# Counting radix digits with the masks stationary instead of the experts' one-hots, and one digit closed a step sooner

## The chip, the cores and the metric

One core of a Trainium2 chip. The metric is the device time of one execution in microseconds; lower is better. The engines are TensorE (PE, with its weight loads PEld), VectorE (DVE), ScalarE (ACT), GpSimd (POOL) and SyncE (SP), each with its own queue in order; they wait for each other through semaphores.

## The reference

Three stages on 3072 tokens of 512 features:

```python
# 1. retention attention, B=4, H=8, S=768, D=64
state = gamma * state + k_t v_t^T ;  y_t = scale * q_t state       # x = y as (3072, 512)
# 2. a mixture with E=8 experts, each takes exactly cap = 384 tokens
logits = x @ w_gate
order = np.argsort(-logits.flatten())
for idx in order:
    tok, e = idx // E, idx % E
    if assigned[tok] >= 0 or counts[e] >= cap: continue
    assigned[tok] = e; counts[e] += 1
x[mask_e] -> relu(x @ w1[e]) @ w2[e]                                # 512 -> 1024 -> 512
# 3. a dense layer pair on every token
h = x @ w_in ; g = where(h > 0, h, exp(min(h, 0)) - 1) ; out = g @ w_out   # 512 -> 2048 -> 512
```

The greedy assignment is what the routing part must reproduce: it finds, eight times, the next expert to be full and the 384 tokens that it gets.

## The kernel before

**Stages.** The attention runs over 24 tiles of 128 tokens (0 to about 112 us) and leaves the gate logits in `lg` ([128, 24 tiles, 8 experts]) and the rows x in DRAM. Then come eight slots, one for each expert. A slot gathers its 384 token rows, and runs them through that expert's two layers and the dense pair as 24 steps: steps 0 to 7 (N1 = 8) are tiles of the expert's hidden layer, steps 8 to 23 are tiles of the dense hidden layer. Each step i has `up` (12 matmuls of 384 columns, L578 to L580) and, two steps later, `down` (12 of 384 columns L592 to L594, or 9 of 512 columns L602 to L604). fp32 values are split in high and low parts, so each product is three matmuls. The first slot's routing stands alone on the path; the routing of slot j+1 runs inside slot j, in a loop over seven slots.

**Routing.** A stage looks for the largest threshold at which some expert has at least CAP = 384 candidates, among keys of 32 bits cut into eight digits of 4 bits. `stand` holds for each token a one-hot of its best free expert, `rest` the key with the digits so far taken off. For a digit:

- `masks` (L937, VectorE) compares `rest` with the thresholds 1 to 15: `mask` is [128, 24 tiles, 15].
- `count_wide` (L524, TensorE) multiplies `stand` by `mask` for the 24 tiles. It takes 12 tiles at a time: the one-hots of 16 tiles (16 x 8 = 128 columns) are stationary, the masks of 12 tiles (180 columns) move. The products of a tile's one-hots with another tile's masks come out too, and are thrown away.
- `pred_wide` (VectorE) takes the blocks of the same tile with the table `tile_of` (`own`, L962), adds them up (L965), and places each row under its own expert with `expert_of` (`tally_e`, L966).
- `spread_wide` (L530, TensorE) sums `tally_e` over the partitions with ones.
- `pick_wide` (VectorE) takes the largest expert's count (L973), counts the thresholds that reach CAP (L974 and the read of its accumulator), and takes the digit off `rest` (L975); if another digit follows, it writes the masks.

After the eighth digit `finish_a1` counts each expert's candidates that remain (L985, L988 into `cnt_eb`), TensorE sums them (`totals`, L535), and `finish_a2`, `finish_a3` name the expert and its members.

**Order.** It is written out by hand. In steps 2 to 7 TensorE's queue is count, up, spread, down; `slot` on VectorE runs `pred_wide` ahead of a step's own work and `pick_wide` beside it. The seventh and eighth digits lie in the steps around N1: count n+7 comes behind up(N1+1), spread n+7 behind down(N1) in step N1+2, `totals` behind down(N1+1) in step N1+3. A dense step on VectorE is `beside()`, then the ELU's addition (L1090, waits for ScalarE's exp, L806), then the low part of the hidden tile (L1095, waits for ScalarE's rounding). ScalarE, after that rounding, rounds a tile of w_out (`wb0h`, `wb1h`), and GpSimd makes its low part (L1312), which `down` waits for.

In the first slot's routing the same digits are taken with narrow matmuls (`count`, L512: 24 matmuls, one for each tile), and the masks are written in halves.

Of the kernel before, what the change touches and what calls it, by code (L numbers as in the profile page):

```python
# [18 lines left out]
BF16 = mybir.dt.bfloat16  # L19
# [3 lines left out]
ALU = mybir.AluOpType  # L23
# [2 lines left out]

P = 128
DIGITS = 8
NT = 15
GROUPS = 4  # L30
SLOT_LINKS = 73
CLOCK = 448
# [2 lines left out]
def shape_tables(B, H, S, D, E):  # L35

    tiles = B * S // P
    gamma = 1.0 - 2.0 ** (-5.0 - np.arange(H, dtype=np.float64))
    s = np.arange(P)
    scale = 1.0 / np.sqrt(D)  # L40
    lag = s[None, :] - s[:, None]
    by_half = np.r_[0:H:2, 1:H:2]
    decay = np.where(lag[:, None, :] >= 0, gamma[None, :, None] ** np.maximum(lag, 0)[:, None, :], 0.0) * scale
    head = 2 * np.arange(H // 2)[None, :] + (s[:, None] >= D)
    chunks = P * np.arange(S // P)
    q_decay = gamma[head][:, None, :, None] ** (chunks[None, 1:, None, None] + s - S / 2.0) * scale
    k_decay = gamma ** (S / 2.0 - chunks[None, :, None] - s[:, None, None])
    ones = np.ones((P, 1))
    parts = {
        "ident": np.eye(P),  # L50
        "digit": ones * np.arange(1, NT + 1)[None, :],
        "prio": ones * (E - np.arange(E))[None, :],
        "eidx": ones * np.arange(E)[None, :],
        "token": (np.arange(tiles)[None, :] * P + s[:, None] - tiles * P // 2),
        "iota": ones * (s[None, :] + 1),
        "lower": (s[:, None] < s[None, :]) * 1.0,

        "tile_of": (s[:, None] // E == np.arange(12)[None, :]) * 1.0,
        "expert_of": (s[:, None] % E == np.arange(E)[None, :]) * 1.0,

        "decay": decay[:, by_half].reshape(P, -1),
        "k_decay": k_decay.reshape(P, -1),
        "q_decay": q_decay.reshape(P, -1),
    }
    cols, at = {}, 0
    for name, a in parts.items():
        cols[name] = (at, at + a.shape[1])
        at += a.shape[1]
    return np.concatenate(list(parts.values()), axis=1).astype(np.float32), cols
# [24 lines left out]
def build(nc, dims, qk, kv, w_gate, w1, w2, w_in, w_out, consts, out, cols):  # L94
# [13 lines left out]
    STEPS = N1 + N2  # L108
    TPG = TILES // GROUPS
    HALF = TILES // 2  # L110
    SET = TILES // 2
    ROWS = P // E
    FIRST = (3, 5)
    assert CPB - 2 == N2 // B and D == 64 and H * D == DM == 512 and N1 == 8 and N2 == 16 and TB == 3 and TILES % 2 == 0

    x_rows = nc.dram_tensor("x_rows", [N, DM], F32, kind="Internal").ap()

    with ExitStack() as ctx:
        def sb(name, shape, dt=F32):
            return ctx.enter_context(nc.sbuf_tensor("sb_" + name, shape, dt))  # L120
# [61 lines left out]
        best = sb("best", [P, TILES])  # L182
        pick3 = sb("pick3", [P, TILES, E])
        pick1 = sb("pick1", [P, TILES])
        stand = sb("stand", [P, HALF + ROWS, E], BF16)
        free = sb("free", [P, TILES])
        key_s = sb("key_s", [P, TILES], I32)
        key = sb("key", [P, TILES], I32)
# [3 lines left out]
        rest = sb("rest", [P, TILES])  # L192
        mask = sb("mask", [P, TILES, NT], BF16)
        full = sb("full", [E, NT], BF16)
        own = sb("own", [P, SET, NT])
        tally_e = sb("tally_e", [P, E, NT], F16)
        ones_h = sb("ones_h", [P, P], F16)
        most = sb("most", [P, NT])
# [76 lines left out]

            eng.sem_inc(passed, 1)

        COUNTS = slice(128, 128 + SET * NT)
        SUMS = slice(320, 320 + E * NT)
        TALLY = slice(448, 448 + NT)  # L280

        block = ctx.enter_context(nc.Block())

# [120 lines left out]
        def _(pe):  # L404
# [116 lines left out]
            def count_wide(n):  # L521
                pe.wait_ge(mask_ok, n + 1)
                for z in range(0, TILES, SET):
                    last = mm(bank[6][:, COUNTS], stand[:, z:z + ROWS, :].rearrange("p c e -> p (c e)"),  # L524
                              mask[:, z:z + SET, :].rearrange("p c t -> p (c t)"), start=(z == 0), stop=(z == TILES - SET))
                last.then_inc(cnt_done, 1)

            def spread_wide(n):
# [325 lines left out]
        def _(dve):  # L854
# [104 lines left out]
            def pred_wide(n):  # L959

                dve.wait_ge(cnt_done, n + 1)
                link(vec.tensor_tensor(own[:, :, :], bank[6][:, COUNTS].rearrange("p (c t) -> p c t", c=SET),  # L962
                                       const("tile_of").unsqueeze(2).broadcast_to([P, SET, NT]), ALU.mult))
                tally = bank[6][:, TALLY]
                link(vec.tensor_reduce(tally, own[:, :, :].rearrange("p c t -> p t c"), AX, ALU.add))  # L965
                vec.tensor_tensor(tally_e[:, :, :], tally.unsqueeze(1).broadcast_to([P, E, NT]),  # L966
                                  const("expert_of").unsqueeze(2).broadcast_to([P, E, NT]),
                                  ALU.mult).then_inc(full_ok, 1)

            def pick_wide(n, again=True):  # L970
# [11 lines left out]

            def finish_a1(s):

                link(vec.scalar_tensor_tensor(out=pick3[:, :, :], in0=bc_e(rest[:, :]), scalar=0.0, in1=stand[:, 0:TILES, :],  # L985
                                              op0=ALU.is_ge, op1=ALU.mult))
                with nc.allow_low_precision(reason="a row's count is at most TILES, exact in bf16"):
                    vec.tensor_reduce(cnt_eb[:, :], pick3[:, :, :].rearrange("p t e -> p e t"), AX, ALU.add).then_inc(cnte_ok, 1)  # L988
# [7 lines left out]
                link(vec.tensor_scalar(closing[:, :], fill[:, :], fill_max[:, 0:1], None, ALU.is_equal))  # L996

            def finish_a3(s):
                link(vec.tensor_tensor(pick3[:, :, :], stand[:, 0:TILES, :], row_e(closing[:, :]), ALU.mult))
                link(vec.tensor_reduce(member[:, :], pick3[:, :, :], AX, ALU.add))  # L1000
                vec.scalar_tensor_tensor(out=above[:, :], in0=rest[:, :], scalar=0.0, in1=member[:, :], op0=ALU.is_gt, op1=ALU.mult)
                link(vec.scalar_tensor_tensor(out=tied[:, :], in0=rest[:, :], scalar=0.0, in1=member[:, :], op0=ALU.is_equal, op1=ALU.mult))
                vec.tensor_tensor_scan(run_above, above[:, :], zeros[:, :], 0.0, ALU.add, ALU.add)
                vec.tensor_tensor_scan(run_tied, tied[:, :], zeros[:, :], 0.0, ALU.add, ALU.add).then_inc(row_ok, 1)
                link(vec.tensor_tensor(e_sum[:, :], closing[:, :], const("eidx"), ALU.mult))
                link(vec.tensor_reduce(e_val[:, :], e_sum[:, :], AX, ALU.add))
                vec.tensor_copy(e_int[:, :], e_val[:, :]).then_inc(e_ok, 1)
# [96 lines left out]
            def slot(j, more):  # L1104
# [19 lines left out]
                def current():  # L1124
# [3 lines left out]
                before = {STEPS - 2: lambda: split_slot(j + 1, 0), STEPS - 1: lambda: split_slot(j + 1, 2)}  # L1128
                beside = {N1: lambda: pick_wide(n + 6),
                          N1 + 1: lambda: pred_wide(n + 7),  # L1130
                          N1 + 3: lambda: (pick_wide(n + 7, again=False), finish_a1(j + 1), current()),
                          N1 + 4: lambda: (finish_a2(j + 1), finish_a3(j + 1)),
                          N1 + 6: lambda: (finish_b(j + 1), finish_b2(j + 1)),
                          N1 + 7: lambda: (onehots(j + 1, 0), onehots(j + 1, 1)),
# [25 lines left out]
            for n in range(TILES):  # L1160
# [16 lines left out]
                if n == 1:  # L1177
                    dve.wait_ge(c_ld, 16)
                    vec.memset(ones_b[:, :], 1.0)
                    vec.memset(ones_h[:, :], 1.0)  # L1180
                    vec.memset(stand[:, TILES:, :], 0.0)
                    vec.memset(free[:, :], 1.0)
                    vec.tensor_copy(iota_first, const("iota").unsqueeze(2).broadcast_to([P, P, TPG]))
                    link(vec.tensor_copy(lower_b[:, :], const("lower")))
# [193 lines left out]
```

## Time and profile before

| | |
|---|---|
| median of 3 runs | 1013.9 us (1013.56 to 1015.0) |
| the profiled execution | 1013.09 us, span 1011.3 us |
| TensorE busy | 980.2 us, 97% of the span, 6652 matmuls |
| VectorE, ScalarE, GpSimd busy | 62%, 52%, 37% |
| mean granted TensorE clock | 0.98 |
| counts in the seven looped slots | 56, of 2 matmuls each |

Times are microseconds from the span's start unless marked ns. A line number (L524) is that of the kernel. A matmul's time in the profile runs to the end of its results; matmuls overlap, so what one costs the array is read from the distance of starts. "[0.28 <-DVE sb_cnt_eb L988]" is idle time ahead of an instruction and who ended it.

### The profile page before, as it was taken

To read this page: it belongs to the slowest core of one execution; us is meant where nothing else is said; L and a number is where in the kernel's file an instruction comes from. 1 tells how busy PE (TensorE), PEld (TensorE's weight loads), DVE (VectorE), ACT (ScalarE), POOL (GpSimd) and SP (SyncE) were. 2 spreads that over 40 slices of the span, in tenths; PEclk is the share of its full clock that TensorE was granted. 3 is DMA by queue.
4 is the path that set the end of the run, shared out by engine and by line. 5 is a ranking of instruction groups with operands and counts; after the bars stand their busy time and mean duration, and the time that the engine had idled before them with its cause. 6 is when DMAs were issued, how large, how long until landed. Compare 5 with 4: busy or idle time off the path is not lost.

```text
span 1011.3 us, 18994 instructions
## 1 busy us (share of the span) xinstructions
PE 980.2 (97%) x6652; PEld 881.6 (87%) x6652; DVE 630.8 (62%) x1555; ACT 522.8 (52%) x1065; POOL 375.0 (37%) x305
## 2 busy tenths in 40 slices
PE   7999788999999999999999999999999999999997
PEld 5888657988998889889998999899988998899996
DVE  4766765677566757675767666766677566742322
ACT  3666523455535563656355644555455535563653
POOL 3666112234432433343423342344234432434332
PEclk9999968999999999999999999999999999999999
DMA  9888458041002300050004000410041002300000
GB/s 331 298 325 290 147 194 285 1 158 41 32 0 86 111 0 31 7 190 0 31 0 175 22 31 0 166 31 31 0 165 32 31 0 90 107 0 33 1 1 32
DMA packets 34023, 88.63 MB, mean 88 GB/s; under 512 B 3392, under 2 KB 5056, under 8 KB 33984
## 3 DMA queue, kind: packets, MB, share of 16 engines
q1 hardware_dynamic: 26688, 69.23, 19.2%
q0 software_dynamic: 3840, 12.59, 3.9%
q10 hardware_dynamic: 3456, 6.29, 1.7%
q8 instruction: 25, 0.41, 0.2%
q14 instruction: 14, 0.11, 0.0%
HBM read 75.51 MB, written 12.58 MB: 87 GB/s over the span
## 4 chain that ended last, share of the span: by engine, by line
PE 78%; DVE 6%; issue 4%; DMA 4%; ACT 3%; POOL 3%; SPq 0%; POOLq 0%; DVEq 0%; ACTq 0%
PE bank L578 12%; PE bank L580 12%; PE bank L579 12%; PE bank L604 8%; PE bank L603 8%; PE bank L602 8%; PE bank L592 5%; PE bank L594 4%; PE bank L593 4%; DMA sb_kv_in<-in_kv 2%; POOL sb_q_dec L1258 1%; DVE bank L1090 1%; POOL sb_k_dec L1249 1%; PE bank L559 1%; DMA x_rows<-sb_scores 1%
## 5 line engine op out<-in xcount | busy, mean ns | idle before, releaser
L578 PE MATMUL bank<-sb_yTh,sb_w_in_h 128*128 128x384 f32 x512 | 176.9, 346 | 0.0
L580 PE MATMUL bank<-sb_yTh,sb_w_in_l 128*128 128x384 f32 x512 | 172.3, 337 | 0.0
L579 PE MATMUL bank<-sb_yTl,sb_w_in_h 128*128 128x384 f32 x512 | 171.9, 336 | 0.0
L1312 POOL TENSOR_TENSOR sb_wb1l<-sb_w_out_raw,sb_wb1h 128x512 fp32r<-128x512 f32 x63 | 86.6, 1374 | 190.5 <-ACT sb_wb1h L703 190.4
L1312 POOL TENSOR_TENSOR sb_wb0l<-sb_w_out_raw,sb_wb0h 128x512 fp32r<-128x512 f32 x64 | 89.8, 1403 | 163.0 <-ACT sb_wb0h L703 163.0
L1090 DVE SCALAR_TENSOR_TENSOR bank<-bank,sb_h_pos 128x384 f32<-128x384 f32 x128 | 72.1, 563 | 93.1 <-ACT bank L806 90.8
L802 ACT ACTIVATE sb_h_neg<-bank 128x384 f32<-128x384 f32 x128 | 62.7, 490 | 77.5 <-PE bank L580 76.4
L578 PEld LDWEIGHTS bank<-sb_yTh,sb_w_in_h 128*128 128x128 f32 x512 | 96.4, 188 | 2.5
L579 PEld LDWEIGHTS bank<-sb_yTl,sb_w_in_h 128*128 128x128 f32 x512 | 96.3, 188 | 2.4
L580 PEld LDWEIGHTS bank<-sb_yTh,sb_w_in_l 128*128 128x128 f32 x512 | 96.1, 188 | 0.0
L1312 POOL TENSOR_TENSOR sb_wb1l<-sb_w_raw,sb_wb1h 128x512 fp32r<-128x512 f32 x32 | 41.1, 1286 | 94.0 <-ACT sb_wb1h L703 94.0
L1312 POOL TENSOR_TENSOR sb_wb0l<-sb_w_raw,sb_wb0h 128x512 fp32r<-128x512 f32 x32 | 41.2, 1287 | 81.3 <-ACT sb_wb0h L703 81.2
L806 ACT ACTIVATE bank<-sb_h_neg 128x384 f32<-128x384 f32 x128 | 63.5, 496 | 4.0
L803 ACT ACTIVATE sb_h_pos<-bank 128x384 f32<-128x384 f32 x128 | 62.7, 490 | 0.0
L703 ACT ACTIVATE sb_wb0h<-sb_w_out_raw 128x512 fp32r<-128x512 f32 x64 | 40.0, 625 | 13.3 <-PE bank L594 13.3
L578 PE MATMUL bank<-sb_xTh,sb_wa0h 128*128 128x384 f32 x128 | 45.7, 357 | 0.9 <-DVE sb_xTl L1155 0.9
L578 PE MATMUL bank<-sb_xTh,sb_wa1h 128*128 128x384 f32 x128 | 45.2, 353 | 0.0
L703 ACT ACTIVATE sb_hid2h<-bank 128x384 fp32r<-128x384 f32 x48 | 23.6, 491 | 39.5 <-DVE bank L1090 39.0
L580 PE MATMUL bank<-sb_xTh,sb_wa0l 128*128 128x384 f32 x128 | 43.9, 343 | 0.0
L579 PE MATMUL bank<-sb_xTl,sb_wa0h 128*128 128x384 f32 x128 | 43.8, 342 | 0.0
L579 PE MATMUL bank<-sb_xTl,sb_wa1h 128*128 128x384 f32 x128 | 43.5, 340 | 0.0
L580 PE MATMUL bank<-sb_xTh,sb_wa1l 128*128 128x384 f32 x128 | 43.4, 339 | 0.0
(275 smaller groups left out, 2620.3 us busy)
## 6 DMA issues: line engine op xcount, KB each, us to landing
sb_w_raw<-in_moe_w SPq DMA_DIRECT2D x14, 2048.0 KB, 10.5
sb_qk_in<-in_qk SPq DMA_DIRECT2D x24, 512.0 KB, 5.0
sb_kv_in<-in_kv SPq DMA_DIRECT2D x24, 512.0 KB, 5.6
x_rows<-sb_scores ACTq DMA_DIRECT2D x24, 256.0 KB, 2.1
sb_w_in_raw<-in_w_in SPq DMA_DIRECT2D x16, 256.0 KB, 5.3
sb_w_out_raw<-in_w_out SPq DMA_DIRECT2D x16, 256.0 KB, 9.2
sb_w_raw<-in_moe_w SPq DMA_DIRECT2D x4, 768.0 KB, 7.3
sb_tables<-in_consts SPq DMA_DIRECT2D x5, 256.0 KB, 7.5
```

Of the source, the lines that this page charges most:

```text
L578: mm(o, high[:, j, :], a[0][:, j, :], start=(j == 0), stop=False)
L579: mm(o, high[:, j, :], a[1][:, j, :], start=False, stop=False)
L580: last = mm(o, low[:, j, :], a[0][:, j, :], start=False, stop=(j == KT - 1))
L602: mm(o, hid[i % 3][0][:, a], wb[r][0][:, :], start=(i == N1), stop=False)
L603: mm(o, hid[i % 3][0][:, a], wb[r][1][:, :], start=False, stop=False)
L604: last = mm(o, hid[i % 3][1][:, a], wb[r][0][:, :], start=False, stop=(i == STEPS - 1))
L703: return nc.scalar.activation(o, i, ACT.Copy)
L802: nc.scalar.activation(h_neg[i % 2][:, :], h, ACT.Relu, scale=-1.0).then_inc(neg_ok, 1)
L803: nc.scalar.activation(h_pos[i % 2][:, :], h, ACT.Relu).then_inc(neg_ok, 1)
L806: nc.scalar.activation(h, h_neg[i % 2][:, :], ACT.Exp, scale=-1.0).then_inc(exp_ok, 1)
L1090: vec.scalar_tensor_tensor(out=h, in0=h, scalar=1.0, in1=h_pos[i % 2][:, :], op0=ALU.subtract, op1=ALU.add).then_inc(elu_ok, 1)
L1312: gp.tensor_tensor(wb[i % 2][1][:, :], raw, wb[i % 2][0][:, :].bitcast(F32), ALU.subtract).then_inc(wb_lo, 1)
```

## The change

NT goes from 15 to 16: there is a sixteenth threshold, which no key reaches by itself. With it the masks of eight tiles are 8 x 16 = 128 columns, and they become the stationary operand; the one-hots of the same eight tiles, 64 columns, move. A count is three matmuls instead of two. The result has a row for each tile and threshold and a column for each tile and expert, so `own` is [8 tiles, 8 experts], the sum leaves 8 values, and `tally_e` spreads them with `digit_of` in place of `expert_of`. `stand` loses its padding. Beside this, the `pick_wide` of the eighth digit moves from the `beside` of step N1+3 to that of step N1+2.

```diff
-NT = 15
+NT = 16
...
-        "tile_of": (s[:, None] // E == np.arange(12)[None, :]) * 1.0,
-        "expert_of": (s[:, None] % E == np.arange(E)[None, :]) * 1.0,
+        "tile_of": (s[:, None] // NT == np.arange(P // NT)[None, :]) * 1.0,
+        "digit_of": (s[:, None] % NT == np.arange(NT)[None, :]) * 1.0,
...
-    SET = TILES // 2
-    ROWS = P // E
+    SET = P // NT
...
-        stand = sb("stand", [P, HALF + ROWS, E], BF16)
+        stand = sb("stand", [P, TILES, E], BF16)
...
-        own = sb("own", [P, SET, NT])
+        own = sb("own", [P, SET, E])
...
-        COUNTS = slice(128, 128 + SET * NT)
+        COUNTS = slice(128, 128 + SET * E)
         SUMS = slice(320, 320 + E * NT)
-        TALLY = slice(448, 448 + NT)
+        TALLY = slice(448, 448 + E)
...
                 for z in range(0, TILES, SET):
-                    last = mm(bank[6][:, COUNTS], stand[:, z:z + ROWS, :].rearrange("p c e -> p (c e)"),
-                              mask[:, z:z + SET, :].rearrange("p c t -> p (c t)"), start=(z == 0), stop=(z == TILES - SET))
+                    last = mm(bank[6][:, COUNTS], mask[:, z:z + SET, :].rearrange("p c t -> p (c t)"),
+                              stand[:, z:z + SET, :].rearrange("p c e -> p (c e)"), start=(z == 0), stop=(z == TILES - SET))
...
-                link(vec.tensor_tensor(own[:, :, :], bank[6][:, COUNTS].rearrange("p (c t) -> p c t", c=SET),
-                                       const("tile_of").unsqueeze(2).broadcast_to([P, SET, NT]), ALU.mult))
+                link(vec.tensor_tensor(own[:, :, :], bank[6][:, COUNTS].rearrange("p (c e) -> p c e", c=SET),
+                                       const("tile_of").unsqueeze(2).broadcast_to([P, SET, E]), ALU.mult))
                 tally = bank[6][:, TALLY]
-                link(vec.tensor_reduce(tally, own[:, :, :].rearrange("p c t -> p t c"), AX, ALU.add))
-                vec.tensor_tensor(tally_e[:, :, :], tally.unsqueeze(1).broadcast_to([P, E, NT]),
-                                  const("expert_of").unsqueeze(2).broadcast_to([P, E, NT]),
+                link(vec.tensor_reduce(tally, own[:, :, :].rearrange("p c e -> p e c"), AX, ALU.add))
+                vec.tensor_tensor(tally_e[:, :, :], tally.unsqueeze(2).broadcast_to([P, E, NT]),
+                                  const("digit_of").unsqueeze(1).broadcast_to([P, E, NT]),
                                   ALU.mult).then_inc(full_ok, 1)
...
                 beside = {N1: lambda: pick_wide(n + 6),
                           N1 + 1: lambda: pred_wide(n + 7),
-                          N1 + 3: lambda: (pick_wide(n + 7, again=False), finish_a1(j + 1), current()),
+                          N1 + 2: lambda: pick_wide(n + 7, again=False),
+                          N1 + 3: lambda: (finish_a1(j + 1), current()),
...
-                    vec.memset(stand[:, TILES:, :], 0.0)
```

## Rows read from the trace of the kernel before

**Rows 1.** Windows: us, busy us of each engine, granted clock, DMA share, GB/s.
```profile
156.00:163.00 7.00, 6.17 (x21) 6.20 (x22) 3.16 (x6) 2.70 (x7) 0.34 (x1) 0.54 0.96 321
480.00:586.00 106.00, 105.72 (x592) 95.80 (x591) 71.49 (x174) 55.53 (x114) 38.52 (x31) 1.00 0.16 54
```

**Rows 2.** TensorE's timeline around a count: start, us, engine, line, operation.
```profile
501.06 0.34 PE L594 MATMUL bank<-sb_hid0h,sb_wb1l 128*128 128x384 f32 x1
501.24 0.33 PE L524 MATMUL bank<-sb_mask,sb_stand 128*128 128x180 bf16 x2
...
501.62 0.34 PE L579 MATMUL bank<-sb_xTl,sb_wa0h 128*128 128x384 f32 x1
```

**Rows 3.** TensorE's timeline around the spread of the same digit.
```profile
503.56 0.23 PE L530 MATMUL bank<-sb_tally_e,sb_ones_h 128*128 128x120 f16 x1
...
503.86 0.34 PE L593 MATMUL bank<-sb_hid1l,sb_wb0h 128*128 128x384 f32 x1
```

**Rows 4.** TensorE's timeline around the totals, in step N1+3 of the same slot.
```profile
527.51 0.40 PE L604 MATMUL bank<-sb_wb1h,sb_hid0l 128*128 128x512 f32 x1
528.18 0.18 PE L535 MATMUL bank<-sb_cnt_eb,sb_ones_b 128*128 128x8 bf16 x1 [0.28 <-DVE sb_cnt_eb L988]
528.22 0.43 PE L578 MATMUL bank<-sb_yTh,sb_w_in_h 128*128 128x384 f32 x1
528.49 0.34 PE L579 MATMUL bank<-sb_yTl,sb_w_in_h 128*128 128x384 f32 x1
```

**Rows 5.** Waits of the weight loads: us in total, times, longest us.
```profile
PEld bank L535 <- DVE sb_cnt_eb L988: 5.0, 7, 0.7
```

**Rows 6.** VectorE's timeline in steps N1+2 and N1+3.
```profile
524.17 0.57 DVE L1090 SCALAR_TENSOR_TENSOR bank<-bank,sb_h_pos 128x384 f32<-128x384 f32 x1 [1.25 <-ACT bank L806]
525.29 0.56 DVE L1095 TENSOR_TENSOR sb_hid1l<-bank,sb_hid1h 128x384 fp32r<-128x384 f32 x1 [0.56 <-ACT sb_hid1h L703]
525.77 0.27 DVE L973 TENSOR_REDUCE sb_most<-bank 128x15 f32<-128x120 f32 x1
...
526.29 0.90 DVE L975 TENSOR_SCALAR sb_rest<-sb_rest,sb_n_digit 128x24 f32<-128x24 f32 x1
527.22 0.36 DVE L985 SCALAR_TENSOR_TENSOR sb_pick<-sb_rest,sb_stand 128x192 f32<-128x192 f32 x1
527.61 0.52 DVE L988 TENSOR_REDUCE sb_cnt_eb<-sb_pick 128x8 bf16<-128x192 f32 x1
```

**Rows 7.** Timelines of ScalarE and GpSimd in the same steps.
```profile
525.16 0.62 ACT L703 ACTIVATE sb_wb0h<-sb_w_out_raw 128x512 fp32r<-128x512 f32 x1
...
522.93 1.29 POOL L1312 TENSOR_TENSOR sb_wb1l<-sb_w_out_raw,sb_wb1h 128x512 fp32r<-128x512 f32 x1 [8.09 <-ACT sb_wb1h L703]
525.86 1.29 POOL L1312 TENSOR_TENSOR sb_wb0l<-sb_w_out_raw,sb_wb0h 128x512 fp32r<-128x512 f32 x1 [1.64 <-ACT sb_wb0h L703]
```

**Rows 8.** Timelines of VectorE and GpSimd in step N1+7.
```profile
542.40 0.95 DVE L1059 TENSOR_TENSOR sb_onehot<-sb_consts,sb_row_in 128x768 f16<-128x768 f32 x1
...
542.49 2.01 POOL L1312 TENSOR_TENSOR sb_wb0l<-sb_w_out_raw,sb_wb0h 128x512 fp32r<-128x512 f32 x1 [3.29 <-ACT sb_wb0h L703]
```

**Rows 9.** Groups by line and form: busy us, mean ns, idle us before them.
```profile
L937 DVE TENSOR_TENSOR sb_mask<-sb_rest,sb_consts 128x360 bf16<-128x360 f32 x57 | 30.3, 532 | 1.7
L965 DVE TENSOR_REDUCE bank<-sb_own 128x15 f32<-128x180 f32 x56 | 27.3, 488 | 1.9
L962 DVE TENSOR_TENSOR sb_own<-bank,sb_consts 128x180 f32<-128x180 f32 x56 | 19.1, 341 | 7.5 <-PE bank L524 7.5
L524 PEld LDWEIGHTS bank<-sb_mask,sb_stand 128*128 128x128 bf16 x112 | 6.6, 99 | 9.5 <-issue 9.5
```

**Rows 10.** TensorE's timeline: the index matmuls of a slot.
```profile
545.21 0.47 PE L548 MATMUL bank<-sb_payload,sb_onehot 128*128 128x3 f16 x12
```

**Rows 11.** TensorE's timeline at the first spread of the first slot.
```profile
165.78 0.34 PE L580 MATMUL bank<-sb_xTh,sb_wa0l 128*128 128x384 f32 x1
166.71 0.23 PE L530 MATMUL bank<-sb_tally_e,sb_ones_h 128*128 128x120 f16 x1 [0.59 <-DVE sb_tally_e L966]
```

More of the change, by code:

```diff
@@ L110, in build @@
     HALF = TILES // 2
-    SET = TILES // 2
-    ROWS = P // E
+    SET = P // NT
     FIRST = (3, 5)
-    assert CPB - 2 == N2 // B and D == 64 and H * D == DM == 512 and N1 == 8 and N2 == 16 and TB == 3 and TILES % 2 == 0
+    assert CPB - 2 == N2 // B and D == 64 and H * D == DM == 512 and N1 == 8 and N2 == 16 and TB == 3 and TILES % SET == 0
     x_rows = nc.dram_tensor("x_rows", [N, DM], F32, kind="Internal").ap()
@@ L983, in finish_a1 @@
             def finish_a1(s):
-                link(vec.scalar_tensor_tensor(out=pick3[:, :, :], in0=bc_e(rest[:, :]), scalar=0.0, in1=stand[:, 0:TILES, :],
+                link(vec.scalar_tensor_tensor(out=pick3[:, :, :], in0=bc_e(rest[:, :]), scalar=0.0, in1=stand[:, :, :],
                                               op0=ALU.is_ge, op1=ALU.mult))
@@ L998, in finish_a3 @@
             def finish_a3(s):
-                link(vec.tensor_tensor(pick3[:, :, :], stand[:, 0:TILES, :], row_e(closing[:, :]), ALU.mult))
+                link(vec.tensor_tensor(pick3[:, :, :], stand[:, :, :], row_e(closing[:, :]), ALU.mult))
                 link(vec.tensor_reduce(member[:, :], pick3[:, :, :], AX, ALU.add))
```

## The prediction

> **What bounds the kernel now.** I read the windows first. Between 163 and 905 us the kernel goes seven times through one expert's slot, and in such a stretch TensorE is busy 105.72 of 106.00 us at full granted clock, while VectorE has 71.5 and GpSimd 38.5 [rows 1]. So a slot costs what TensorE's queue costs. Work on VectorE is free there as long as nobody on TensorE waits for it, and to price the change I need the array time of each small matmul and the places where the array waits. The timeline of TensorE gives both. A matmul of 384 columns is followed by the next one after 0.175 us (L594 to L524), one of 512 columns, in proportion, after 0.23. Around a count the starts of L594 and L579 are 0.56 apart, where two plain matmuls would have taken 0.35: a count costs 0.21 [rows 2]. From a spread to the second matmul behind it are 0.30, where one plain matmul takes 0.175: 0.13, with no wait in front [rows 3]. The totals stand differently: L604 is through at 527.51 + 0.23 = 527.74 and L535 starts at 528.18. The array stood for 0.44, released by cnt_eb from VectorE's L988 [rows 4]. The waits list seven such waits [rows 5]. These 7 x 0.44 = 3.1 us are all that the steady slots lose to routing, beside the small matmuls themselves. No other place in the seven slots has an array wait near this size, except the first spread, at 166.71 [rows 11].
>
> **Why cnt_eb is late.** VectorE's queue in that step is: L1095 at 525.29, then the last pick (L973 525.77, L974, L975 526.29), then L985 527.22 and L988 527.61, over at 528.13 [rows 6]. L975 took 0.90 us. GpSimd's L1312 ran from 525.86 to 527.15 [rows 7], and L975 ended at 527.19: it stood until GpSimd was through. So the pick costs 1.45 us where it stands.
>
> **The step that is moved.** The last pick (L973, L974 with the read of its accumulator, L975; no DMA) goes one step up, to before the ELU addition L1090 of step N1+2. It now waits for the spread, at the same place in TensorE's queue as before. Back from 527.74 over nine matmuls of 512 and twelve of 384 columns and the spread's own 0.13 that is 523.42. About 0.23 for the matmul's result [rows 3] and 0.03 to hand over: L973 starts near 523.68, L975 0.52 later at 524.20 (the distance of L973 and L975 in rows 6), and it ends by 524.47 if it takes what L973 takes. GpSimd's instruction before it ends at 524.22 [rows 7], and it starts after L1090 of step N1+1, which comes some 0.3 earlier by the shorter prediction of the digit (below): no collision, or one of 0.02. Queued behind the pick is L1090, which ran at 524.17 and now starts at about 524.50, 0.33 later. Behind L1090 are ScalarE's rounding and wb0h (525.16, now 525.49), GpSimd's L1312 behind that, and L1095 (525.29, now 525.62). TensorE wants all of these in down(N1+2), which comes after the twelve matmuls of up(N1+4): 528.22 + 12 x 0.175 = 530.3. L1095 is over at 526.2 and L1312 by 527.7, so more than 2 us of cover remain. If that cover were gone, the price would be the 0.33 x 7 = 2.3 us.
>
> L985 then follows L1095 by 0.48 (as L973 did): 526.10. L988 follows by 0.39 and ends at 527.01, 0.7 before TensorE reaches 527.74. The delicate point is GpSimd. Its L1312 follows wb0h: 525.49 + 0.62 + 0.08 = 526.19, 0.09 after L985 starts. Both hang on the same ScalarE copy, so this distance is fixed. The trace has the same neighbourhood later in the slot: L1059 starts behind L1095 at 542.40 and takes 0.95, L1312 comes at 542.49 and takes 2.01 instead of 1.29 [rows 8]. There VectorE came first and GpSimd waited. I take this order for L985. The Trainium skill ("SBUF — State Buffer", Who interferes with whom) states it as an exclusive lock that whoever issues first holds for the whole instruction, for VectorE instructions with two SBUF inputs, and that a tensor_reduce never contends; by that rule too L985 goes through and L988 is not touched, and the opposite order is the rival below. The small copy L1126 behind L988 may wait for GpSimd until 527.6. It holds up only L1090 of step N1+3, to 527.65; before, that one ran behind L988, near 528.1, against TensorE's next up at 528.22; now the up starts at 527.78, so the distance is as before.
>
> So the stall goes whole: **-3.1 us**. Bounds: 0, and -3.1.
>
> **The counts.** Seven slots of eight counts, 56. Each had two matmuls of 180 columns and gets three of 64. What does one more short matmul cost? A count differs from a spread by one leading matmul of 180 columns: 0.21 - 0.13 = 0.08. The last small matmul costs no columns: a spread of 120 columns costs 0.13, and the totals of 8 cost 528.49 - 528.18 - 0.175 = 0.135 [rows 3, 4]. There the next fp32 weight load is what takes the time. So three matmuls cost 0.13 + 2x. By columns x = 64/180 x 0.08 = 0.03. The floor is twelve index matmuls, three columns wide with 128 stationary columns of f16, in 0.47 us. Less 0.17 for the tail of the last that is 0.027 each, weight loads included [rows 10]. The nearest row from above is the 0.08 of 180 columns; beyond it stands the weight load's own 0.099 [rows 9], which would be paid if none were hidden. In rows 10 they are hidden, behind even fewer columns, so I take 0.03, near the floor: a count costs 0.19, **56 x -0.02 = -1.2 us**. Bounds: x = 0.027 gives -1.5, x = 0.08 gives +4.5, x = 0.099 gives +6.6. The Trainium skill ("TensorE: Matmul & The Clock Gate", Back-to-back issue gap) gives a sustained spacing of about 81 ns for load and matmul pairs of 128 columns; as an estimate from that page the sum of this part would be +4.6 instead of -1.2. The spread grows from 120 to 128 columns, all behind the weight load: 0.
>
> **VectorE's other terms.** L937 takes 0.532 for 360 elements, L962 0.341 for 180 [rows 9]: 1.06 ns an element and 0.15 fixed. L962 falls to 64 elements (-0.12). L965 takes 0.488 for 180, that is 1.9 ns an element beyond the fixed part; with 64 it falls to 0.27 (-0.22). L966, L973 and L974 grow by under 0.01 each, the mask of 384 by 0.025. In 55 of 56 digits the matmuls between count and spread cover this chain (no idle before L530 [rows 3]), and it is worth nothing. The first is not covered: TensorE is free at 165.96 and the spread starts at 166.71 [rows 11]. The chain there is 0.33 shorter: **-0.3 us**, bounds 0 and -0.35. In the first stage (114 to 142 us) the digits' masks stand bare between pick and count: 24 more elements over both halves, 0.025, times eight: **+0.2 us**. The constants' table and the dropped memset lie in the attention part, hidden behind its loads.
>
> **Sum.** -3.1 - 1.2 - 0.3 + 0.2 = -4.4 us. The profiled execution took 1013.09 (span 1011.3), so it would be 1008.7. The median shown is 1013.9, 0.8 above; the forecast for a median is **1009.5 us**, 0.43% faster.
>
> **Rivals.** (1) GpSimd gets in ahead of L985. For it speaks that the gap is 0.09 us, and that L975 was caught in just this way. Against it, that the gap is fixed and in rows 8 falls to VectorE. Then L985 ends near 527.75, L988 near 528.28, the totals start at 528.33: a stall of 0.6 instead of 0.44, +1.1 in place of -3.1. Sum -0.2: 1013.7, and the move does not do what it is said to do. (2) The short matmul costs some 0.055, halfway: counts +1.7, sum -1.5: 1012.4. For it: no row has 64 columns of bf16. (3) The skill's spacing holds as a mechanism here: each pair of weight load and matmul costs what the 180-column one costs in rows 2, 0.08 whatever its columns. Counts +4.5, sum +1.3: 1015.2. Against it is rows 10. (4) The other side: the masks' weight loads are not hidden at all, since the masks were written just before, 0.099 each. Counts +6.6, sum +3.4: 1017.3, slower. It decides from x = 0.087 on, where the counts' loss passes 5.2. For it: the stationary operand is now one that VectorE has just written, which no count had before. Against it: the one-hots of L548 were as fresh, and their loads were hidden at 0.027 [rows 10]. (5) The clock: from 156 to 163 us the granted clock is 0.54 [rows 1], that is mostly 1.2 GHz, after TensorE had waited for the gather. The first stage now takes 0.2 longer, and the stretch at the low level can fall otherwise; 7 us of it cost up to 3.2 us, either way.
>
> **Numbers.** Forecast 0.72, its own range 1008.0 to 1011.0. Rival (1) 0.08, (2) 0.09, (3) 0.04, (4) 0.04, (5) toward slower 0.03. Range 1007.9 to 1012.8: it holds the forecast and (2); (1), (3), (4), (5) stay out. Within 0.2% (2 us, what can be told from no change) fall (1), (3) and most of (5); (4) is slower. Faster 0.8, same 0.13, slower 0.07.
>
> **What would show it.** Right: L535 starts 0.23 us after the L604 before it, with no wait; L975 takes 0.24 everywhere, also in step N1+2; L985 0.36 and L1312 behind it some 1.55; L594 to L579 around a count 0.535; the slot shorter by 0.6 us; the spread near 166.4. Wrong: L985 of about 1.6 us; more than 0.56 around a count; an idle array before L602 of down(N1+2), which would mean that the later ELU is not covered.

## The result and the profile after

The changed kernel took 1007.93 us (median of 7, 1003.01 to 1009.37) against 1013.56 us (median of 7, 1012.99 to 1015.25): a ratio of 0.9942 with a 95% interval of 0.9925 to 0.9959. The profiled execution took 1008.85 us with a span of 1007.0, against 1013.09 and 1011.3. The forecast for a median was 1009.5, so the gain came out larger than forecast: 1007.93 lies at the lower edge of the range (1007.9), and below the forecast's own range (1008.0). The ratio applied to 1013.56 gives 1007.7, just under the edge. Four executions of the kernel before that were disturbed (1073 to 5354 us) are left out of all means and ratios of this document.

What the forecast's steps speak of is seen in five views. The lines of the changed kernel are one lower than those of before. First, TensorE's timeline around a count (start, us, engine, line, operation), for [rows 2]:

```profile
503.76 0.34 PE L593 MATMUL bank<-sb_hid1h,sb_wb0l 128*128 128x384 f32 x1
503.94 0.26 PE L523 MATMUL bank<-sb_stand,sb_mask 128*128 128x64 bf16 x3
504.04 0.42 PE L577 MATMUL bank<-sb_xTh,sb_wa1h 128*128 128x384 f32 x1
504.30 0.33 PE L578 MATMUL bank<-sb_xTl,sb_wa1h 128*128 128x384 f32 x1
```

From L593 to L578 it is 0.54 us where it was 0.56. Taken from the nanoseconds of all 56 counts, a count costs 0.186 instead of 0.209; the spread still costs 0.127. Second, the totals, for [rows 4]:

```profile
525.59 0.40 PE L603 MATMUL bank<-sb_wb1h,sb_hid0l 128*128 128x512 f32 x1
525.83 0.18 PE L534 MATMUL bank<-sb_cnt_eb,sb_ones_b 128*128 128x8 bf16 x1
525.87 0.42 PE L577 MATMUL bank<-sb_yTh,sb_w_in_h 128*128 128x384 f32 x1
```

L534 follows L603 by 0.24, with no idle time noted, and the entry of [rows 5] has gone from the waits. Third and fourth, the timelines of VectorE and of GpSimd in the same steps, for [rows 6, 7]:

```profile
521.77 0.29 DVE L972 TENSOR_REDUCE sb_most<-bank 128x16 f32<-128x128 f32 x1 [1.00 <-PE bank L529]
...
522.32 0.24 DVE L974 TENSOR_SCALAR sb_rest<-sb_rest,sb_n_digit 128x24 f32<-128x24 f32 x1
522.68 0.57 DVE L1089 SCALAR_TENSOR_TENSOR bank<-bank,sb_h_pos 128x384 f32<-128x384 f32 x1
523.80 0.56 DVE L1094 TENSOR_TENSOR sb_hid1l<-bank,sb_hid1h 128x384 fp32r<-128x384 f32 x1 [0.56 <-ACT sb_hid1h L702]
524.27 0.35 DVE L984 SCALAR_TENSOR_TENSOR sb_pick<-sb_rest,sb_stand 128x192 f32<-128x192 f32 x1
524.66 0.54 DVE L987 TENSOR_REDUCE sb_cnt_eb<-sb_pick 128x8 bf16<-128x192 f32 x1
525.13 0.68 DVE L1125 COPY sb_idx_cur<-sb_idx_next 128x3 uint32<-128x3 uint32 x1
525.72 0.55 DVE L1089 SCALAR_TENSOR_TENSOR bank<-bank,sb_h_pos 128x384 f32<-128x384 f32 x1
```

```profile
520.78 1.28 POOL L1311 TENSOR_TENSOR sb_wb1l<-sb_w_out_raw,sb_wb1h 128x512 fp32r<-128x512 f32 x1 [7.84 <-ACT sb_wb1h L702]
524.37 1.42 POOL L1311 TENSOR_TENSOR sb_wb0l<-sb_w_out_raw,sb_wb0h 128x512 fp32r<-128x512 f32 x1 [2.30 <-ACT sb_wb0h L702]
```

The pick's L974 now takes 0.24 instead of 0.90. L984 starts 0.10 ahead of GpSimd's L1311 and takes its 0.35; L1311 is the one that waits and takes 1.42 instead of 1.29. L987 ends at 525.20, about 0.6 ahead of L534. The small copy L1125 behind it is caught by L1311 (0.68 instead of 0.15), and nobody waits for it.

Last, the first spread of the first slot, for [rows 11]:

```profile
166.22 0.34 PE L579 MATMUL bank<-sb_xTh,sb_wa0l 128*128 128x384 f32 x1
166.90 0.23 PE L529 MATMUL bank<-sb_tally_e,sb_ones_h 128*128 128x128 f16 x1 [0.34 <-DVE sb_tally_e L965]
```

TensorE waits 0.50 here (166.90 - 166.22 - 0.175), where it waited 0.75.

**Two parts of the kernel, two kinds of time.** The last matmul starts at 1003.68 us in the trace of before and at 999.43 after, so from the first spread to the last matmul it is 1003.68 - 166.71 = 836.97 against 999.43 - 166.90 = 832.53: 4.44 us less. This stretch repeats to 0.1 us (832.53, 832.42 and 832.41 in three traces of the changed kernel), and so the experiments are read from it. What lies ahead of the first spread (attention, first routing, gather, first expert tiles) does not repeat. The table gives, for each trace of this study, the start of the first `up`, of the first spread, the stretch from there to the last matmul, and a steady slot (the fifth distance between the first spreads of two slots). `count_twice`, `late_finish` and `later_finish` were executed once each, and all that is said of them is read from that one trace.

```
                     first up   first spread   spread to last   steady slot
before                156.83      166.71          836.97          106.07
changed               158.06      166.90          832.53          105.44
again                 154.05      161.06          832.42          105.41
again_2               156.93      166.38          832.41          105.41
move_only             154.55      161.89          833.92          105.62
counts_only           159.73      169.29          833.96          105.64
table_width           161.20      171.31          837.07          106.13
first_spread          160.91      170.19          832.28          105.45
count_twice           157.76      166.36          836.44          106.05
late_finish           156.20      164.79          832.49          105.41
later_finish          153.25      161.85          837.08          106.10
```

### The profile page after: what moved, and what is told of

It reads as the page before. It is cut to its first block, busy times and chain, and to the rows that moved or that the text cites. A ratio compares the mean times of both kernels' runs of the same rounds, so it can differ in the third digit from the quotient of the medians.

```text
span 1007.0 us, 19106 instructions
## 1 busy us (share of the span) xinstructions
PE 975.7 (97%) x6708; PEld 879.4 (87%) x6708; DVE 614.8 (61%) x1554; ACT 522.4 (52%) x1065; POOL 376.8 (37%) x305
## 4 chain that ended last, share of the span: by engine, by line
PE 88%; DMA 3%; issue 3%; POOL 2%; DVE 2%; ACT 1%; POOLq 0%; SPq 0%; DVEq 0%; ACTq 0%
PE bank L577 14%; PE bank L579 13%; PE bank L578 13%; PE bank L603 9%; PE bank L602 9%; PE bank L601 9%; PE bank L591 5%; PE bank L593 4%; PE bank L592 4%; DMA sb_kv_in<-in_kv 2%; PE bank L443 1%; PE bank L447 1%; PE bank L558 1%; PE bank L457 1%; POOL sb_q_dec L1257 1%
## 5 line engine op out<-in xcount | busy, mean ns | idle before, releaser
L578 PE MATMUL bank<-sb_yTl,sb_w_in_h 128*128 128x384 f32 x512 | 171.9, 336 | 0.0
L1311 POOL TENSOR_TENSOR sb_wb1l<-sb_w_out_raw,sb_wb1h 128x512 fp32r<-128x512 f32 x63 | 86.6, 1375 | 181.7 <-ACT sb_wb1h L702 181.6
L1311 POOL TENSOR_TENSOR sb_wb0l<-sb_w_out_raw,sb_wb0h 128x512 fp32r<-128x512 f32 x64 | 90.9, 1421 | 167.2 <-ACT sb_wb0h L702 167.2
L578 PEld LDWEIGHTS bank<-sb_yTl,sb_w_in_h 128*128 128x128 f32 x512 | 96.3, 188 | 2.4
L1311 POOL TENSOR_TENSOR sb_wb1l<-sb_w_raw,sb_wb1h 128x512 fp32r<-128x512 f32 x32 | 41.2, 1288 | 92.4 <-ACT sb_wb1h L702 92.4
L1311 POOL TENSOR_TENSOR sb_wb0l<-sb_w_raw,sb_wb0h 128x512 fp32r<-128x512 f32 x32 | 41.2, 1286 | 81.3 <-ACT sb_wb0h L702 81.1
L972 DVE TENSOR_REDUCE sb_most<-bank 128x16 f32<-128x128 f32 x56 | 16.3, 290 | 56.6 <-PE bank L529 56.6
L578 PE MATMUL bank<-sb_xTl,sb_wa0h 128*128 128x384 f32 x128 | 43.7, 342 | 0.0
L578 PE MATMUL bank<-sb_xTl,sb_wa1h 128*128 128x384 f32 x128 | 43.0, 336 | 0.0
```

The costliest lines, as they stand in the source:

```text
L578: mm(o, high[:, j, :], a[1][:, j, :], start=False, stop=False)
L1311: gp.tensor_tensor(wb[i % 2][1][:, :], raw, wb[i % 2][0][:, :].bitcast(F32), ALU.subtract).then_inc(wb_lo, 1)
```

## The experiments

**The changed kernel again, twice.** No edit.

> The changed kernel unaltered, timed again. The sum of the prediction says 4.4 us under the kernel before (a ratio of 0.9957). The measured ratio was 0.9942, that is 5.9 us. If the sum is right and the rest is spread of the stages ahead of the first expert step, more rounds draw the ratio towards 0.995, and from the first up to the last down the profile again shows 5.4 to 5.5 us less than before, whatever lies ahead of it. If the change has an effect that the sum lacks, the ratio stays at 0.994 or below, and the same surplus shows in the same stage each time.

> The changed kernel unaltered once more. From the first spread to the last matmul the traces so far show 832.4 to 832.5 us against 837.0 of before, whatever lies ahead; this should stand again to 0.1 us. Ahead of it the traces differ by 7 us for causes that have nothing to do with the change (the low granted clock holds for 24 to 44 us there). If that is all, the ratio of these runs lies between the two measured before, 0.9942 and 0.9974, near the sum's 0.9956. If the change also acts on the attention or the first routing, it stays on one side of that.

The medians were 1009.49 and 1008.66 us, the ratios 0.9974 (0.9955 to 0.9993) and 0.9969 (0.9946 to 0.9991). Both lie above the first ratio; `again` went past the 0.995 that was expected of it, and `again_2` lies between the two before it, as expected, but close to the upper one. What `again` expected from the first `up` on did not hold: 5.5 us less than before in the first trace (841.37 against 846.85), but 7.4 and 5.0 less in the repeats. The stretch from the first spread on was 832.42 and 832.41: this part of the gain repeats to 0.1 us. Over all 31 runs of the changed kernel the mean is 1008.4 (standard deviation 2.4), over 61 runs of the kernel before 1011.9 (2.7), a difference of -3.5 us with a 95% interval of about 1.1 either way. The sum's -4.4 lies inside, but only because the first comparison is in the pool: the 24 later runs of the changed kernel (mean 1008.6) against the 54 later ones of the kernel before (1011.6) give -3.0, give or take 1.2. So the whole time does not confirm the -4.4 that the trace shows from the first spread on; whether the change costs something like 1 us ahead of it, or this is chance, stays open. That the first comparison shows more (-5.6, or -5.9 by its ratio) came mostly from the kernel before: its seven runs lay between 1012.99 and 1015.25 (mean 1013.9, 2.2 above the later mean), while its later runs went from 1006.15 to 1017.07 us. The seven of the changed kernel were 1.1 under their later mean.

Where the scatter arises can be read from the traces. `again_2` and `again` are the same kernel. The columns are from:to, us, busy us of the five engines with their instructions, granted clock, DMA share, GB/s; first `again_2`, then `again`:

```profile
149.00:156.00 7.00, 4.08 (x18) 2.19 (x16) 0.69 (x2) 0.37 (x1) 1.88 (x2) 0.95 0.40 115
156.00:163.00 7.00, 6.31 (x23) 6.11 (x22) 3.16 (x6) 2.79 (x7) 0.25 (x1) 0.56 0.92 323
```

```profile
149.00:156.00 7.00, 5.91 (x30) 4.29 (x29) 3.50 (x7) 1.64 (x4) 0.71 (x1) 1.00 0.59 173
156.00:163.00 7.00, 6.57 (x40) 5.99 (x39) 4.71 (x13) 4.07 (x8) 2.57 (x2) 1.00 1.05 385
```

The first matmul of the first `up` in the same two traces:

```profile
156.93 0.66 PE L577 MATMUL bank<-sb_xTh,sb_wa0h 128*128 128x384 f32 x1 [0.69 <-DVE sb_xTl L1155]
```

```profile
154.05 0.41 PE L577 MATMUL bank<-sb_xTh,sb_wa0h 128*128 128x384 f32 x1 [1.01 <-DVE sb_xTl L1155]
```

And what the weight loads of the transposes of the gathered rows waited for, between 140 and 163 us, in the same order:

```profile
PEld bank L688 <- DMA sb_xg<-x_rows,sb_idx_next: 3.3, 2, 2.3
```

```profile
PEld bank L688 <- DMA sb_xg<-x_rows,sb_idx_next: 0.3, 1, 0.3
```

In `again_2` TensorE waits 3.3 us for the gather and then runs its first expert tiles mostly at 1.2 GHz (granted clock 0.56); in `again` it hardly waits, and they run at 2.4 GHz. From the first `up` to the first spread it is 9.45 us in the one and 7.01 in the other.

Over all eleven traces the time ahead of the first spread varies in three places. The attention: the first count of the first routing starts between 116.2 and 120.9 us. The gather: from the last index matmul of the routing to the last transpose of a gathered row it takes 9.6 to 14.1 us. The first tiles: from the first `up` to the first spread it takes 7.0 to 10.1. The routing between the first two does not vary: from its first count to its last index matmul it is 25.6 to 25.7 us in every trace, before and after. The two traces with the shortest first tiles, `again` and `move_only`, got through the transposes in 1.5 and 3.0 us and have no low clock in those tiles; the six with 8.8 us and more took 4.3 to 5.3 for the transposes. The relation is not strict: `later_finish` took 2.4 and still had the low clock from 153.4 to 156.8 us. No edit here tested whether the wait for the gather brings the low clock. In the traces of the changed kernel and of before the low level holds for 31 to 34 us ahead of 163 us, in table_width for 40, in move_only for 24. Over the 31 runs of the changed kernel the whole time and the time at low clock are correlated by 0.59, over 54 of before by 0.60, which is about a third of the variance.

**The move alone.**

```diff
-                          N1 + 3: lambda: (pick_wide(n + 7, again=False), finish_a1(j + 1), current()),
+                          N1 + 2: lambda: pick_wide(n + 7, again=False),
+                          N1 + 3: lambda: (finish_a1(j + 1), current()),
```

> The kernel before with the last pick alone moved one step up, counts as they were. The sum: the stall of 0.44 us ahead of the totals goes in all seven slots, nothing else changes: -3.1 us, ratio 0.9969. The pick is followed by L1090 about 0.3 us later than before, and no wait of TensorE comes of it. Rival: GpSimd gets the shared ports ahead of L985; then L985 takes 1.6 us, the stall is 0.6 us and the kernel 1.1 us slower. Second rival: with the longer prediction of the digit the moved L975 collides with GpSimd at its start; worth at most 0.1 us.

Median 1008.41, ratio 0.9967 (0.994 to 0.9995). From the first spread on 833.92, that is -3.05; the seven waits are gone and no new one came. L985 started 0.09 ahead of GpSimd's L1313, which took 1.42, as in the changed kernel. Predicted -3.1.

**The counts alone.**

```diff
-                          N1 + 2: lambda: pick_wide(n + 7, again=False),
-                          N1 + 3: lambda: (finish_a1(j + 1), current()),
+                          N1 + 3: lambda: (pick_wide(n + 7, again=False), finish_a1(j + 1), current()),
```

(against the changed kernel).

> The changed kernel with the last pick put back in step N1+3; the counts, the sixteenth threshold and the tables stay. The sum: counts -0.023 x 56 = -1.3, first spread -0.3, masks of the first stage +0.2: -1.4 us, ratio 0.9986. The stall ahead of the totals stays at 0.44 us. If instead the surplus of the changed kernel belongs to the new layout of tables and counts, this run shows -2.5 to -3.

Median 1009.78, ratio 0.9979 (0.9957 to 1.0002). From the first spread on 833.96: -3.01, more than twice the -1.3 that was expected there. The expectation failed. The counts do cost 0.023 less each, but the stall ahead of the totals also fell, from 0.44 to 0.26. VectorE's timeline in counts_only, then GpSimd's, then TensorE's at the totals:

```profile
526.07 0.56 DVE L1094 TENSOR_TENSOR sb_hid1l<-bank,sb_hid1h 128x384 fp32r<-128x384 f32 x1 [0.56 <-ACT sb_hid1h L702]
...
527.08 0.89 DVE L974 TENSOR_SCALAR sb_rest<-sb_rest,sb_n_digit 128x24 f32<-128x24 f32 x1
528.00 0.36 DVE L984 SCALAR_TENSOR_TENSOR sb_pick<-sb_rest,sb_stand 128x192 f32<-128x192 f32 x1
528.39 0.56 DVE L987 TENSOR_REDUCE sb_cnt_eb<-sb_pick 128x8 bf16<-128x192 f32 x1
```

```profile
523.71 1.29 POOL L1310 TENSOR_TENSOR sb_wb1l<-sb_w_out_raw,sb_wb1h 128x512 fp32r<-128x512 f32 x1 [7.82 <-ACT sb_wb1h L702]
526.64 1.30 POOL L1310 TENSOR_TENSOR sb_wb0l<-sb_w_out_raw,sb_wb0h 128x512 fp32r<-128x512 f32 x1 [1.63 <-ACT sb_wb0h L702]
```

```profile
528.52 0.40 PE L603 MATMUL bank<-sb_wb1h,sb_hid0l 128*128 128x512 f32 x1
529.01 0.18 PE L534 MATMUL bank<-sb_cnt_eb,sb_ones_b 128*128 128x8 bf16 x1
```

L974 is caught by GpSimd as before (0.89). But L1094 starts 2.45 us ahead of L603 (526.07 to 528.52), where before it was 2.22 (525.29 to 527.51, [rows 4, 6]). Where the chain moved is seen one step earlier, in step N1+1: VectorE in the kernel before, then VectorE and ScalarE in counts_only:

```profile
521.05 0.28 DVE L966 TENSOR_TENSOR sb_tally_e<-bank,sb_consts 128x120 f16<-128x120 f32 x1
521.25 0.56 DVE L1090 SCALAR_TENSOR_TENSOR bank<-bank,sb_h_pos 128x384 f32<-128x384 f32 x1
```

```profile
521.77 0.29 DVE L965 TENSOR_TENSOR sb_tally_e<-bank,sb_consts 128x128 f16<-128x128 f32 x1
522.02 0.57 DVE L1089 SCALAR_TENSOR_TENSOR bank<-bank,sb_h_pos 128x384 f32<-128x384 f32 x1
521.50 0.50 ACT L805 ACTIVATE bank<-sb_h_neg 128x384 f32<-128x384 f32 x1
```

The eighth digit's `pred_wide` lies on VectorE ahead of the ELU addition of this step (L1090), whose exp is already done before. Shorter, it lets that addition go 0.24 us earlier (6.50 ahead of the last L603 instead of 6.26), as early as the exp allows (over at 522.00); with it go ScalarE's rounding, its next exp, and so the whole chain that ends in cnt_eb. So in this place VectorE's shorter work was on the path: 0.19 us less wait in each slot, 1.3 in seven. With 1.3 for the counts that is 2.6 of the 3.01; the other 0.4 us is spread over shifts of 0.01 to 0.02 us of matmuls behind the counts and behind the index matmuls, whose cause is not shown. In the full change the same 0.19 falls into a wait that the move has removed already, and the two parts together give 4.44 us instead of 3.05 + 3.01 = 6.06. The shared wait is 1.3 of these 1.6 us; the rest lies in the same small shifts.

**The width of the table alone**, on the kernel before.

```diff
         "expert_of": (s[:, None] % E == np.arange(E)[None, :]) * 1.0,
+        "pad": ones * np.zeros((1, 5)),
```

> The kernel before with five unused columns in the constants' table, so that the table has 4096 columns, its routing part 464, as in the changed kernel; all tensors behind it lie where they lie there. No other difference. The sum gives 0 (ratio 1.000). The rival, that the width of the table's rows or the place of the tensors speeds the attention stage or the loads, gives -1 to -1.5 us (ratio 0.9985 to 0.999), and it would carry the surplus.

Median 1012.89, ratio 1.0006 (0.9984 to 1.0027); from the first spread on 837.07, a steady slot 106.13. The layout does nothing in the slots. For the stages ahead the interval leaves -1.6 us open, but not in the median. No share of the surplus is seen in it. The padding widens the constants' table alone: `stand`, `mask` and `own` keep the sizes of before, so the tensors behind them do not lie as in the changed kernel, and their place is not tested.

**Each count done twice.**

```diff
-                for z in range(0, TILES, SET):
+                for z in (*range(0, TILES, SET), *range(0, TILES, SET)):
```

> The changed kernel with the three matmuls of each looped count done twice, the second set starting anew, so the result is the same. The measured count of 0.186 against the spread's 0.127 says that a matmul of 64 columns with its weight load costs 0.0295 us. Three more in 56 counts: +5.0 us from the first spread to the last matmul, 837.5. The rival, a spacing of about 0.08 for each pair whatever its columns, gives +13.4, and a weight load that is not hidden (0.099) +16.6.

```profile
505.22 0.34 PE L593 MATMUL bank<-sb_hid1h,sb_wb0l 128*128 128x384 f32 x1
505.40 0.35 PE L523 MATMUL bank<-sb_stand,sb_mask 128*128 128x64 bf16 x6
505.59 0.42 PE L577 MATMUL bank<-sb_xTh,sb_wa1h 128*128 128x384 f32 x1
505.85 0.34 PE L578 MATMUL bank<-sb_xTl,sb_wa1h 128*128 128x384 f32 x1
```

L593 to L578 is 0.63 against 0.54: 0.09 for three more, 0.030 each, as predicted. The stretch grew by 4.0 us and not by 5.0, which is 0.024 for each of 168 matmuls: some is given back in the matmuls behind them. Both exclude 0.08. The second set loads the same masks as the first; in the changed kernel's own count, whose masks are as VectorE left them, the distances of the three are also 0.03 to 0.04, so fresh weights cost nothing more.

**The order at the shared ports.** A spare reduction on VectorE goes in front of `finish_a1`, first of 8 elements, then of 192:

```diff
-                          N1 + 3: lambda: (finish_a1(j + 1), current()),
+                          N1 + 3: lambda: (spare(), finish_a1(j + 1), current()),
...
+            def spare():
+                vec.tensor_reduce(e_val[:, :], fill[:, :], AX, ALU.max)          # late_finish
+                vec.tensor_reduce(member[:, :], lg[:, :, :], AX, ALU.max)        # later_finish
```

> The changed kernel with one spare reduction of 8 elements on VectorE (it doesn't touch the ports it shares with GpSimd) in front of the first instruction of finish_a1, in step N1+3. It takes some 0.1 to 0.2 us of the queue. If the order of the two at the shared ports decides, GpSimd's L1311 now starts first (it came 0.09 after L984 in the changed kernel), L984 waits for its end and takes about 1.3 instead of 0.35, and the totals wait 0.5 us or more in each of seven slots: +3.5 to +4.5 us from the first spread to the last matmul, 836 to 837. If the order doesn't matter, L984 takes 0.35, the totals have 0.6 us to spare, and nothing changes: 832.5.

This one told nothing apart: the reduction took only 0.07 us of the queue, the first instruction of finish_a1 started at 522.22 and GpSimd's at 522.24, and the stretch stayed at 832.49. It shows how near the order stands to turning: 0.02 us ahead was enough.

> As the kernel with a spare reduction, but of 192 elements, since the one of 8 delayed finish_a1 by 0.07 us only, and its first instruction still came 0.02 us ahead of GpSimd. This one delays it by about 0.28 us, so that GpSimd's instruction starts some 0.19 us ahead. If the order at the shared ports decides, the first instruction of finish_a1 takes 1.3 to 1.4 us, its sum ends 0.5 us after TensorE asks for it, and the kernel loses 3.5 to 4.5 us from the first spread to the last matmul: 836 to 837. If it does not, 832.5 us stay, since 0.55 us of room are left.

VectorE, GpSimd and TensorE in later_finish:

```profile
520.61 0.56 DVE L1098 TENSOR_TENSOR sb_hid1l<-bank,sb_hid1h 128x384 fp32r<-128x384 f32 x1 [0.56 <-ACT sb_hid1h L702]
521.09 0.34 DVE L984 TENSOR_REDUCE sb_member<-sb_lg 128x24 f32<-128x192 f32 x1
521.35 1.34 DVE L988 SCALAR_TENSOR_TENSOR sb_pick<-sb_rest,sb_stand 128x192 f32<-128x192 f32 x1
522.72 0.49 DVE L991 TENSOR_REDUCE sb_cnt_eb<-sb_pick 128x8 bf16<-128x192 f32 x1
```

```profile
521.18 1.29 POOL L1315 TENSOR_TENSOR sb_wb0l<-sb_w_out_raw,sb_wb0h 128x512 fp32r<-128x512 f32 x1 [2.29 <-ACT sb_wb0h L702]
```

```profile
522.40 0.40 PE L603 MATMUL bank<-sb_wb1h,sb_hid0l 128*128 128x512 f32 x1
523.27 0.18 PE L534 MATMUL bank<-sb_cnt_eb,sb_ones_b 128*128 128x8 bf16 x1 [0.47 <-DVE sb_cnt_eb L991]
```

L988 stood until GpSimd ended at 522.47 and took 1.34 instead of 0.35. The totals waited 0.64 (523.27 - 522.40 - 0.23), and 837.08 us is 4.6 more than the changed kernel, just above what was expected: 0.28 us of added work cost 0.65 us in each slot. That is the mechanism of the prediction's rival (1), and it takes the whole gain of the change in the slots.

**One step further in the first slot.** The first digit's prediction goes ahead of hidden tile 1's low part there:

```diff
                     def before(d=d):
-                        pred_wide(n + d)
+                        if not (isinstance(j, int) and d == 0):
+                            pred_wide(n + d)
...
-            step(1, 1, None, 0)
+            step(1, 1, None, 0, before=lambda: pred_wide(DIGITS))
```

> The changed kernel, and in the first slot alone the first digit's prediction on VectorE goes one step up, ahead of the low part of hidden tile 1. TensorE then doesn't wait 0.50 us ahead of the first spread. Expected: the first count to the first spread falls by 0.5 us, the rest from the first spread on stays at 832.5, the time falls by 0.5 us, which timing can't tell from nothing. Rival: the low part of hidden tile 1 and what ScalarE and VectorE queue behind it come 0.9 us later and TensorE waits for them in down(0) or up(3); then the gain comes back as a wait within the next 5 us.

```profile
170.01 0.34 PE L579 MATMUL bank<-sb_xTh,sb_wa0l 128*128 128x384 f32 x1
170.19 0.23 PE L529 MATMUL bank<-sb_tally_e,sb_ones_h 128*128 128x128 f16 x1
```

The wait of 0.50 ahead of the first spread is gone, and the stretch behind it is 832.28, so nothing was given back. Median 1006.80, ratio 0.996 (0.9937 to 0.9982), beside 0.9969 of the changed kernel on the same chip. By the trace this is the best version, by the wait of 0.50 and 0.1 to 0.25 us behind it. Timing cannot tell the two apart.

## Where the prediction was right and where it failed

- **The stall at the totals, -3.1.** Right, term and mechanism. move_only gave -3.05; L974 takes 0.24; in the changed kernel all steps of the new order came within about 0.1 us of the places worked out relative to TensorE, down to the copy L1125 that waits for GpSimd.
- **The order at the shared ports.** Right, with VectorE 0.10 ahead (predicted 0.09), and the rival was real: later_finish turned the order and paid 0.64 for the stall (the rival said 0.6). The rule cited from the Trainium skill ("SBUF — State Buffer", Who interferes with whom), that whoever issues first holds the ports for the whole instruction and that a reduction doesn't contend, is borne out both ways: 1.42 against 1.29 for GpSimd, 1.34 against 0.35 for VectorE, and L987 at 0.54 beside a running L1311, where L988 took 0.52 alone before. GpSimd paid less for its wait than was expected (1.42 instead of some 1.55).
- **The counts, -1.2.** Right: 56 x -0.023 = -1.3. A 64-column pair costs 0.030, as taken, and rivals (2) to (4) fall. The spacing of 81 ns that the Trainium skill ("TensorE: Matmul & The Clock Gate", Back-to-back issue gap) gives for pairs of 128 columns does not bind the 64-column pairs here; the measurement decides.
- **VectorE's shorter work is worth nothing in 55 of 56 digits.** Wrong as a statement about the kernel before, and with it what was expected of counts_only, that the wait stays at 0.44. counts_only shows it worth 0.19 us a slot while the pick stands in step N1+3. I looked only at the matmuls between count and spread, and not at what is queued behind the prediction of the eighth digit. In the sum it did no harm, since the move takes that wait away whole.
- **First spread -0.3, first stage +0.2.** The first was -0.25. Of the second the trace shows about +0.01 a digit: the two mask halves take 0.63 instead of 0.60, but from masks to masks it is 120.60 to 122.73, 2.13 us, beside 2.12 (118.79 to 120.91) before. So +0.1 at most.
- **The step that failed is the last one, from the sum to a time and a range.** The sum for the slots was -4.3 (-3.1 - 1.2), and the trace has -4.44 from the first spread on. I set the sum off from a median of three runs, 1013.9, that lay within 1.5 us, gave the forecast a range down to 1008.0 only, and gave the stages ahead of the slots a chance of 0.03, toward slower alone. The runs showed that the starting point was 2 us too high: the kernel before takes 1011.9 us in the mean of 61 runs. And they showed that the time ahead of the slots scatters with a standard deviation of 2.4 to 2.7 us, to both sides, in kernels that are the same. From 1011.9 the sum gives 1007.5 us, beside a measured 1007.93 and a mean of 1008.4 over all 31 runs of the changed kernel. So the term that was mis-sized is the start of the sum, and the width of the range with it, not the gain in the slots. The -5.6 of the first comparison is a larger difference than the change makes from the first spread on, and was drawn by that scatter as far as is known.

What stays open is what moves the three places ahead of the first spread, the end of the attention, the gather and the clock of the first tiles, from one execution to the next; no run here changed anything to find out. It also stays open why the seven runs of before in the first comparison lie so close together and so high.

## What to carry to other kernels

When a queue feeds a packed engine, the slack is counted from what is queued behind the shortened or moved work, not from the next instruction that reads its result; two edits that shorten the same wait are then worth less together than the sum of both alone (4.44 instead of 6.06 us). Where VectorE and GpSimd meet within 0.1 us on the same trigger, ask who is first: a harmless-looking 0.28 us in front of the first one cost 0.65 us a slot. And take the stretch that repeats from the trace (0.1 us here) to judge a change of some tenths of a per cent, and give the whole time the scatter of the stretch that does not. Three runs that lie close together do not say how wide that scatter is.

## What was not expected of the hardware

A small matmul ahead of an fp32 one costs 0.12 to 0.13 us whether it moves 8 columns or 128 (0.131 for the totals behind a wait, 0.124 without one, 0.127 for the spread of 120 and of 128 columns). More of them in front of it cost 0.03 each at 64 columns, where one of 180 columns cost 0.08.

The same kernel gets 1.2 or 2.4 GHz in its first expert tiles from one execution to the next: 9.45 us (`again_2`) or 7.01 us (`again`) from the first `up` to the first spread. The execution that got 1.2 GHz had waited longer for the gathered rows just before (3.3 against 0.3 us).
